# Attention's state update: products per head in two column halves instead of products per pair with a mask

### What is the reference?

```python
# q, k, v: 4 x 8 heads x 768 x 48; beta: 4 x 8 x 768
k_n = k / (norm(k) + 1e-06)
state = zeros((B, H, D, D))
for t in range(S):
    y[:, :, t] = einsum('bhd,bhde->bhe', q[:, :, t], state)
    v_old = einsum('bhde,bhd->bhe', state, k_n[:, :, t])
    state = state + beta_t * einsum('bhd,bhe->bhde', k_n[:, :, t], v[:, :, t] - v_old)
# then: h = relu(x @ w_in) ** 2 @ w_out, and the experts' layer
```

### What does the change do?

Each head gets its own product with 48 columns of weights and 48 moving columns; the products of a pair go to two column halves of the array and so to partitions 0 to 47 and 64 to 111 of PSUM, in the same 48 columns. VectorE copies each half to its place in `stn`, two copies for each group in place of one multiplication with the mask. `stn` is cleared once at the start by GpSimd, and the mask is no longer loaded.

```diff
-        stn = sb("stn", [128, G * PAIRS, 2 * D])
+        stn = sb("stn", [128, G * PAIRS, 2, D])
...
-                    pool.wait_ge(stn_out, s * G + g + 1)
+                    pool.wait_ge(stn_out, 2 * (s * G + g + 1))
...
+            nc.gpsimd.memset(stn[:], 0.0).then_inc(pool_set_up, 1)
...
-                    nc.vector.tensor_tensor(heads(stn, g, PAIRS), bank[:, 6 + g, 0:DM].rearrange("p (a e) -> p a e", a=PAIRS),
-                                            wide(own, PAIRS), ALU.mult).then_inc(stn_out, 1)
+                    for hh in range(2):
+                        rows = slice(HALF * hh, HALF * hh + D)
+                        nc.vector.tensor_copy(heads(stn, g, PAIRS)[rows, :, hh], bank[rows, 6 + g, 0:PAIRS * D].rearrange("p (a d) -> p a d", a=PAIRS)).then_inc(stn_out, 1)
...
-                        last = mm(bank[:, 6 + g, 96 * a:96 * a + 96], kst[:, s % 2, PAIRS * g + a].rearrange("p h d -> p (h d)"),
-                                  x1[:, DM * g + 96 * a:DM * g + 96 * a + 96], start=True, stop=True)
+                        for hh in range(2):
+                            h = 2 * a + hh
+                            last = mm(bank[HALF * hh:HALF * hh + D, 6 + g, D * a:D * a + D], kst[:, s % 2, PAIRS * g + a, hh, 0:D],
+                                      x1[:, DM * g + D * h:DM * g + D * h + D], start=True, stop=True)
...
-                    pe.wait_ge(stn_out, s * G + g + 1)
+                    pe.wait_ge(stn_out, 2 * (s * G + g + 1))
...
-    c32 = np.concatenate([eye, upper, -upper, upper, own], 1).astype(np.float32)
+    c32 = np.concatenate([eye, upper, -upper, upper], 1).astype(np.float32)
```

More of the change, by code:

```diff
@@ L28, in attention @@
     ALU, ACT, AX = mybir.AluOpType, mybir.ActivationFunctionType, mybir.AxisListType
-    ident, own = cf[:, 0:128], cf[:, 512:608]
+    ident = cf[:, 0:128]
     with ExitStack() as ctx:
@@ L240, in advance @@
                 for g in range(G):
-                    pool.wait_ge(stn_out, s * G + g + 1)
+                    pool.wait_ge(stn_out, 2 * (s * G + g + 1))
                     pool.wait_ge(o_ready, s * G + g + 1)
-                    nc.gpsimd.tensor_tensor(held(s, g), held(s, g), heads(stn, g, PAIRS).rearrange("p a (h d) -> p a h d", d=D), ALU.add).then_inc(st_out, 1)
+                    nc.gpsimd.tensor_tensor(held(s, g), held(s, g), heads(stn, g, PAIRS), ALU.add).then_inc(st_out, 1)
             nc.gpsimd.memset(kn[:, :, :, D:HALF], 0.0).then_inc(pool_set_up, 1)
@@ L249, in _ @@
             nc.gpsimd.memset(st[:], 0.0).then_inc(pool_set_up, 1)
+            nc.gpsimd.memset(stn[:], 0.0).then_inc(pool_set_up, 1)
             pool.wait_ge(beta_loaded, 16)
             nc.gpsimd.tensor_scalar(betar[:], beta[:], RES, None, ALU.mult).then_inc(pool_set_up, 1)
-            pool.wait_ge(pool_set_up, 5)
+            pool.wait_ge(pool_set_up, 6)
             pool.wait_ge(s_const, 32)
@@ L593, in ks @@
                     else:
-                        pe.wait_ge(pool_set_up, 5)
+                        pe.wait_ge(pool_set_up, 6)
                     for a in range(PAIRS):
@@ L1461, in constants @@
     eye, upper = (i == t) * 1.0, (i < t) * 1.0
-    d, e = np.arange(C)[:, None], np.arange(2 * D)[None, :]
-    own = ((d // HALF == e // D) & (d % HALF < D)) * 1.0
-    c32 = np.concatenate([eye, upper, -upper, upper, own], 1).astype(np.float32)
+    c32 = np.concatenate([eye, upper, -upper, upper], 1).astype(np.float32)
     levels = [eye, eye + ((t % 2 == 1) & (i == t - 1))]
@@ L1480, in program @@
     with ExitStack() as ctx:
-        cf = ctx.enter_context(nc.sbuf_tensor("cf", [128, 608], f32))
+        cf = ctx.enter_context(nc.sbuf_tensor("cf", [128, 512], f32))
         ch = ctx.enter_context(nc.sbuf_tensor("ch", [128, LEVELS + 2, 128], f16))
```

### Where does the old version spend its time?

The page is one execution under the profiler, slowest core; times in us unless marked ns, Lnnn a source line. Parts: engine busy times, 40 slices in busy tenths (PEclk is TensorE's granted clock), DMA queues, the critical chain, the costliest instruction groups (busy, mean ns, idle before and its releaser), DMA issues. The chain is left out here.

```text
span 1065.2 us, 23793 instructions
## 1 busy us (share of the span) xinstructions
PE 963.7 (90%) x8819; PEld 817.3 (77%) x8820; DVE 597.3 (56%) x1121; ACT 490.3 (46%) x874; POOL 287.3 (27%) x263
## 2 busy tenths in 40 slices
PE   5789999999999499999999999999981399999996
PEld 3578888888888378888888888888860288888986
DVE  6577777777775376544545445445436144444543
ACT  3466666666667355434434434443330133333332
POOL 5656666666653000000000000000001122332322
PEclk9799999999999799999999999999995699999999
DMA  6222333333211588466675665655549977771260
GB/s 145 46 46 76 77 77 76 76 77 77 62 33 32 149 277 302 169 244 218 207 237 177 222 222 192 235 198 206 209 183 349 382 264 281 264 260 50 63 237 13
DMA packets 97271, 178.69 MB, mean 168 GB/s; under 512 B 7866, under 2 KB 66546, under 8 KB 97200
## 3 DMA queue, kind: packets, MB, share of 16 engines
q1 hardware_dynamic: 93968, 170.33, 48.4%
q0 software_dynamic: 2944, 6.75, 1.9%
q10 hardware_dynamic: 288, 0.61, 0.2%
HBM read 111.14 MB, written 68.92 MB: 169 GB/s over the span
## 5 line engine op out<-in xcount | busy, mean ns | idle before, releaser
L931 DVE TENSOR_TENSOR g<-r 128x512 f32<-128x512 f32 x96 | 66.5, 693 | 187.8 <-ACT r L871 187.3
L871 ACT ACTIVATE r<-bank_d 128x512 f32<-128x512 f32 x96 | 57.4, 598 | 221.7 <-PE bank_d L980 221.7
L978 PE MATMUL bank_d<-xh,wi_l 128*128 128x512 f32 x288 | 116.2, 403 | 13.3 <-DVE wo_l L916 13.3
L1331 POOL MEMSET xg<- 128x393 f32 x1 | 0.4, 427 | 467.8 <-POOLq L719 467.8
L978 PE MATMUL bank_d<-gh,wo_l 128*128 128x512 f32 x288 | 114.6, 398 | 0.0
L979 PE MATMUL bank_d<-xl,wi_h 128*128 128x512 f32 x288 | 114.4, 397 | 0.0
L980 PE MATMUL bank_d<-xh,wi_h 128*128 128x512 f32 x288 | 114.2, 397 | 0.0
L980 PE MATMUL bank_d<-gh,wo_h 128*128 128x512 f32 x288 | 113.7, 395 | 0.0
L979 PE MATMUL bank_d<-gl,wo_h 128*128 128x512 f32 x288 | 113.6, 394 | 0.0
L298 ACT ACTIVATE P<-bank_a 128x512 f16<-128x512 f32 x120 | 66.9, 600 | 86.5 <-PE bank_a L575 86.5
L428 DVE TENSOR_TENSOR yh<-bank_a,ch 128x512 f16<-128x512 f32 x144 | 92.5, 683 | 20.9 <-PE bank_a L557 20.9
(11 more groups left out here) (184 smaller groups left out, 2182.4 us busy)
## 6 DMA issues: line engine op xcount, KB each, us to landing
er<-w SPq DMA_DIRECT2D x48, 512.0 KB, 5.1
w_high<-eh SPq DMA_DIRECT2D x48, 512.0 KB, 2.7
w_low<-el SPq DMA_DIRECT2D x48, 512.0 KB, 3.9
w1h<-w_high SPq DMA_DIRECT2D x8, 1536.0 KB, 6.8
w1l<-w_low SPq DMA_DIRECT2D x8, 1536.0 KB, 10.5
w2h<-w_high SPq DMA_DIRECT2D x8, 1536.0 KB, 14.7
w2l<-w_low SPq DMA_DIRECT2D x8, 1536.0 KB, 18.8
x_rows<-row SPq DMA_DIRECT2D x24, 196.5 KB, 3.3
```

The costliest lines, as they stand in the source:

```text
L871: nc.scalar.activation(r[:, f % 2], bank[:, f % 4, :], ACT.Relu).then_inc(r_done, 1)
L931: nc.vector.tensor_tensor(g[:, f % 2], r[:, f % 2], r[:, f % 2], ALU.mult).then_inc(g_done, 1)
L978: mm(dst, al, bh, start=first, stop=False)
```

### How fast was the old version?

| | |
|---|---|
| median of 3 runs | 1066.61 us (1065.84 to 1068.45) |
| profiled execution | 1067.05 us, span 1065.2 us |
| granted TensorE clock, mean | 0.961 of full speed |
| TensorE matmul (PE) busy | 963.7 us, 90% |
| TensorE weight load (PEld) busy | 817.3 us, 77% |
| VectorE (DVE) busy | 597.3 us, 56% |
| ScalarE (ACT) busy | 490.3 us, 46% |
| GpSimd (POOL) busy | 287.3 us, 27% |

### What did the forecast say?

The start of VectorE's last Gram drain was taken to bound each attention step; moving from 213.59 to 213.53 us, it saves at most 0.6 us over ten steps. Forecast: 1066.2 us, between 1063.3 and 1069.6.

### Did it help?

New time over old: 1.0035, so close to no change.

The kernel takes 1070.6 us in the median, against 1066.43 us for the kernel before on the same chips. The ratio is 1.0035 with a 95% interval of 1.0025 to 1.0045, so the change makes the kernel slower by 2.7 to 4.8 us. One of the 22 executions of the changed kernel, at 1905.98 us, counts as slow: it is in the median (1070.3 us without it) and not in the ratio, which compares fast runs alone. The profiled execution has a span of 1070.0 us (1065.2 before), and the whole difference lies in attention: ScalarE's last operation there starts at 363.24 us, 4.81 us later than before. In the settled part a step takes 27.29 us in place of 26.88 (the distance of the same ScalarE operation from step to step, as in the table further down); ten steps carry state, and ten times 0.41 us is 4.1 us.

What follows compares the result with a forecast made beforehand.

Steps and rivals of the forecast that it cites:

- What sets the step: In attention, the start of VectorE's last Gram drain sets the step, through GpSimd's operation and a 16-element VectorE operation.
- TensorE's gain is worth almost nothing: State products per step: TensorE gains 0.1 us, up to 0.9; whatever it gains, ten steps save at most 0.6 us.
- The price of the copies: VectorE's state drain: four copies of 0.35 us, each following at 0.27 us, take 1.14 us, 0.12 us more.
- The strongest way to slower: State drain copies do not overlap, taking 1.4 us; Gram drain 0.3 us late in ten steps, ending at 1069.6 us.
- The memset at the start: The new GpSimd memset falls into idle time at the start.

### Why was the prediction wrong?

The main cause of the slowdown is VectorE's drain of the state. In place of two multiplications that took 1.02 us a step there are four copies that take 1.51 us; this puts off VectorE's next operation, the drain of the last Gram part (products of keys and queries with each other), on which the rest of the step hangs, and lengthens each of ten steps by 0.41 us, 4.1 us in all. Between the medians 4.2 us were measured, by the ratio 3.7 us (2.7 to 4.8). With the copies alone and the old products the kernel took 1070.29 us against 1066.35 us; with the new products alone and one multiplication for each group it took 1065.27 us against the same.

- **What sets the step: right.** The forecast had it that the start of the last Gram drain sets the step, by way of GpSimd's operation and VectorE's short operations behind it. In the kernel before, the changed kernel and six variants the step was 26.62 to 27.30 us, and what is left of it when the time from the drain of Gram part 1 to that start is taken off was 19.76 to 19.78 us.
- **TensorE's gain is worth almost nothing: right, but the gain was mis-sized.** The forecast gave the products 0.1 us a step, up to 0.9 us if the shorter moving side counted; it shows no working for the 0.9, and its own 0.054 us a record, cut in the ratio of 48 to 128 columns, gives 1.2 us (an estimate). From their start to the start of the next product they took 0.86 us in place of 1.84, a gain of 1.0 us. With the old length of the drain the step fell by 0.20 us only, the wait of about 0.18 us that VectorE had had before; the rest became waits, 0.41 us of it ahead of the last Gram products, which need VectorE's drain of the Gram part before. The page "TensorEngine Tiling (Array Packing)" of the Trainium skill warns of this under Performance Considerations, PSUM Bottleneck: tiling speeds up TensorE, but not the evacuation of PSUM. The trace agrees: of the 1.0 us gained on TensorE, 0.20 us a step came through with the drain as long as before.
- **The price of the copies: the step that failed.** The forecast took 0.35 us for a copy, and that was right (0.355 us). It then let each copy start 0.27 us after the one before, as neighbouring VectorE operations overlap by about 0.08 us in the kernel before, and came to 1.14 us for the four. Four multiplications of 192 elements on all 128 partitions do take 1.14 us, and with them the kernel took 1066.44 us, no change. But the copies follow each other at 0.385 us, 1.51 us in all. They alternate between a copy that starts at partition 0 and one that starts at partition 64, and at each such passage the next operation began 0.03 us after the end of the one ahead instead of 0.08 us before it, in each of the ten steps. In an order with one passage instead of three the same four copies took 1.27 us, with 0.03 us at the one passage and an overlap of 0.07 to 0.08 us at the two others; with 64 partitions in place of 48 and three passages they took 1.50 us. The drain behind the copies, back on all partitions, lost its overlap too: 0.03 us after the end. The Trainium skill has this on the page "VectorE: DVE Perf Modes", section "Two Vector instructions with no wait between them": an operation is held until the earlier ones have finished when its input or output starts in another group of 32 partitions than the last one of that memory. By that rule each of these copies but the first would be held, and so would the drain behind them; the trace agrees at each of these four places, with 0.03 us after the end, and at the first copy, which started 0.08 us before the end of the operation ahead.
- **The strongest way to slower: right in kind.** It named copies that do not overlap, 1.4 us for four and 0.3 us a step, ending at 1069.6 us. It was short by the four gaps of 0.03 us, three between the copies and one behind them: the start of the last Gram drain came 0.41 us late. It was priced as an exception, and the range ended at its price, while nothing in the rows had shown two operations on different partitions next to each other. The price of a passage was assumed, not read.
- **The memset at the start: nearly right.** It takes 1.27 us on GpSimd, and VectorE's first short operation takes 0.36 us in place of 0.17; in the variant with copies of 64 partitions, which has the memset too, it takes 0.17 us. The second step of attention was about 1.5 us longer in the trace after than before, 29.84 against 28.35 us, but it was 29.40 us also in the variant that only cut the old multiplications in two, and TensorE's mean granted clock was below full in that stretch: from 50 to 60 and from 60 to 70 us it was 0.85 and 0.81 after, 0.83 and 0.82 in that variant, 0.90 and 0.93 before. In the variant with copies of 64 partitions, whose other steps are as long as the changed kernel's, it was 1.00 in both, and that step took 27.23 us. So of the 1.5 us only 0.41 us, the price of the copies in one step, is the change's.

### What carries over to other kernels?

A drain split over partition halves is not priced by its elements alone: where neighbouring operations of VectorE start at different partitions, count their full durations one behind the other and the gap, here 0.385 us in place of 0.27 us each. Drain both halves with one operation on all partitions if the data can be laid out for it; the one copy for each group took 0.61 us for the step against 1.51 us, and the kernel, with the shorter products, was 0.24% faster than before (1063.96 us; 0.11 to 0.37%), though GpSimd had four additions a step in place of two. And before a product is made shorter, look for the operation whose start sets the rest of the step: the shorter product brings no more than that operation was waiting for it, here 0.2 us of 1.0.

### What did the runs show of the hardware?

- The 32 records of the products per head, 48 columns of weights by 48 moving columns in two column halves, followed each other at (0.92 - 0.21)/31 = 0.023 us, less than half of the 0.054 us ((1.08 - 0.27)/15) of the records with weights of the same 48 columns and 128 moving columns, and a fifth of the (2.00 - 0.275)/15 = 0.115 us of the old products. So twice the number of products took less than half the time.
- A VectorE operation of 192 fp32 elements from PSUM took 0.355 us on 48 partitions, 0.355 us on 64 and 0.347 us on 128, and multiplication (0.346 us) and copy were alike; of what these runs varied, only the partition at which its neighbours start changed when the next one could begin.
